# Two heads of an attention taken together in 64-query tiles, with unrolled steps

## The edit

The two heads of a step share a tile: 64 queries of head 0 and 64 of head 1 stand in the 128 columns of the weights, block-diagonal with zeros, so that one matmul against the keys of both heads (on 64 partitions each) gives both heads' scores. There are nine tiles a step, i + 1 blocks of 64 keys wide, where there were five a head. The scores of step n + 1 are made while the probabilities of step n are transposed. All steps are unrolled. The gate is multiplied into the normalization instead of into v and M. GpSimd takes over the splits of v, M, the output's low part and w1, and the minimum in phi; the first keys are loaded on ScalarE's DMA queue.

```diff
-            def scores(n, a, i):
-                used = {(0, 3): 1, (0, 4): 3, (1, 0): 4, (1, 1): 5, (1, 3): 6, (1, 4): 8}.get((a, i))
-                if used:
-                    pe.wait_ge(exp_done, 1 + n * 10 + used)
-                banks = [(i % 3, 0, PW[i])] if i < 4 else [(1, 0, HALF), (2, HALF, HALF)]
-                for bank, k0, w in banks:
-                    for x, y in PASSES:
-                        m = pe.matmul(ps[:, bank, 0:w], qT[x][:, i * P:(i + 1) * P], kT[a][y][:, k0:k0 + w],
...
+            def scores(n, i):
...
+                freed = {3: 0, 4: 1, 5: 2, 6: 3, 7: 5, 8: 6}.get(i)
+                if freed is not None:
+                    pe.wait_ge(exp_done, tiles(n, freed))
+                at, w = score_place(i), (i + 1) * D
+                pieces = ((0, w),) if w <= 512 else ((0, SPLIT), (SPLIT, w))
+                for k0, k1 in pieces:
+                    for x, y in PASSES:
+                        pe.matmul(ps_flat[:, at + k0:at + k1], qT[x][:, i].rearrange("p a r -> p (a r)"),
+                                  kT[y][:, k0:k1], start=(x, y) == PASSES[0],
+                                  stop=(x, y) == (0, 0) and k1 != w)
+                pe.matmul(ps_flat[:, at + i * D:at + w], identb[:, :], maskb[:, 0:D], start=False, stop=True)\
+                    .then_inc(s_done, 1)
...
+            def prob_transposes(n, i):
+                pe.wait_ge(prob_normed, tiles(n, i))
+                if i == 0:
+                    pe.wait_ge(ph_lo, n + 1)
+                elif i == 8:
+                    pe.wait_ge(pt_lo, evicted(n, i - 1))
+                elif i > 1:
+                    pe.wait_ge(pt_lo, evicted(n, i - 2))
+                for part, (j0, j1) in enumerate(parts(i)):
+                    to = prob_place(i, part).rearrange("p j a r -> p j (a r)")
+                    for j in range(j0, j1):
+                        m = pe.transpose(to[:, j - j0], prob[i][:, j * P:(j + 1) * P], ident[:, :])
+                m.then_inc(t_done, 1)
...
+            def step(n):                                   # TensorE
+                more = n + 1 < STEPS
+                prob_transposes(n, 0)
+                prob_transposes(n, 1)
+                w_products(n, 0)
+                for i in range(2, NT):
+                    if more:
+                        scores(n + 1, i - 2)
+                    prob_transposes(n, i)
+                    if not more:
+                        w_products(n, i - 1)
+                    elif i in (4, 6, 8):
+                        w_products(n, i // 2 - 1)
+                if more:
+                    scores(n + 1, 7)
+                    w_products(n, 4)
+                    scores(n + 1, 8)
+                if n + 2 < STEPS:
+                    k_transposes(n + 2)
+                recall(n, 0)
+                attend(n, 0)
+                if more:
+                    w_products(n, 5)
+                if n + 2 < STEPS:
+                    q_transposes(n + 2)
+                if more:
+                    w_products(n, 6)
+                    w_products(n, 7)
+                recall(n, 1)
+                if more:
+                    phi_transposes(n + 1)
+                    w3_transposes(n + 1)
+                attend(n, 1)
...
+            def step(n):                                   # GpSimd
+                more = n + 1 < STEPS
+                if more:
+                    phi_min(n + 1)
+                values(n)
+                memory(n)
+                if n:
+                    output_lo(n - 1)
+                if more:
+                    z_products(n + 1)
+                    normalize(n + 1, False)
+                    phi_norm(n + 1)
+                if n % 2:
+                    w1_chunk(n // 2)
+                if more:
+                    normalize(n + 1, True)
...
+            def normalize(n, late):
+                hp, _ = step_of(n)
+                pool.wait_ge(rowinv_made, 2 * n + (2 if late else 1))
+                for i in range(EARLY, NT) if late else range(EARLY):
+                    t = prob[i][:, 0:(i + 1) * D]
+                    pool.tensor_scalar(t, t, rowinv[:, i:i + 1], rest_pair[:, hp:hp + 1], ALU.mult, ALU.mult)\
+                        .then_inc(prob_normed, 1)
+
+            def values(n):
+                pool.wait_ge(ld_v, (n + 1) * 64)
+                if n == 0:
+                    pool.wait_ge(v_padded, 1)
+                else:
+                    pool.wait_ge(u_done, 2 * n)
...
+            def step(n):                                   # VectorE
+                more = n + 1 < STEPS
+                prob_rest(n, 0)
+                prob_rest(n, 1)
+                if more:
+                    maxima(n + 1, 0)
+                if n:
+                    sum_rows(n - 1, 1)
+                for i in range(2, NT):
+                    prob_rest(n, i)
+                    if more:
+                        maxima(n + 1, i - 1)
+                    if i == 2 and more:
+                        phi_sum(n + 1)
+                    if i == 5 and more:
+                        phi_norm(n + 1)
...
+                    if i == 7 and more:
+                        invert_rowsums(n + 1, False)
+                if more:
+                    maxima(n + 1, NT - 1)
+                    invert_rowsums(n + 1, True)
+                if n + 2 < STEPS:
+                    k_rest(n + 2)
...
+                sum_rows(n, 0)
+                if n + 2 < STEPS:
+                    q_rest(n + 2)
+                if more:
+                    w_rest(n)
+                    ph_rest(n + 1)
+                    w3_rest(n + 1)
```

More of the change, by code:

```diff
@@ L54, in memory_attention_two_moe_kernel, with tiles, blocks, parts @@
     LAST = S - 4 * P
-    HALF = S // 2
-    LR = 96
+    NT = S // D
+    SPLIT = 256
     SCALE = 1.0 / 8.0
[L58 to L75, removed]
+    assert D == 64 and NT == 9 and CT * P == C and NCH * NC == T
+    def tiles(n, i=NT - 1):
+        return NT * n + i + 1
+    def blocks(i):
+        return i // 2 + 1
+    def parts(i):
+        return ((0, blocks(i)),) if blocks(i) <= 3 else ((0, 3), (3, blocks(i)))
+    PARTS = sum(len(parts(i)) for i in range(NT))
+    def evicted(n, i=NT - 1, part=-1):
+        every = sum(len(parts(t)) for t in range(i))
+        return PARTS * n + every + (len(parts(i)) if part < 0 else part + 1)
+    def score_place(i):
+        return (0, 512, 1024, 0, 512, 1024, 0, 1024, SPLIT)[i]
+    EARLY = 5
     ctx = ExitStack()
@@ L103, in memory_attention_two_moe_kernel @@
-        pT = [t[:, O_PT:O_PT + QT * S].rearrange("p (j s) -> p j s", j=QT) for t in ht]
+        O_PT = WIDE
+        O_W3 = O_PT + 3 * 2 * S
+        O_Q = O_W3 + F
+        O_PH = O_Q + 2 * S
+        O_V = O_PH + S
+        O_M = O_V + QT * P
+        HTW = O_M + P
+        ht = [sb("ht_hi", [P, HTW], f32r), sb("ht_lo", [P, HTW], f32r)]
+        assert O_PT + 2 * FT * NC <= HTW and FT * T <= HTW
+        O_K = 3 * F
+        w_cmb = [t[:, 0:WIDE] for t in ht]
+        pT = [t[:, O_PT:O_PT + 6 * S].rearrange("p (j a s) -> p j a s", j=3, a=2) for t in ht]
@@ L162, in memory_attention_two_moe_kernel, with tokens, attended, k_bank @@
         v4 = v_sb[:, :].rearrange("p (a j d) -> p a j d", a=2, j=QT)
-        def two_banks(b, rows=slice(0, P)):
-            return ps[rows, b:b + 2, 0:HALF]
+        W_BANK, T_BANK, U_BANK = 3, 4, 6
+        U_FLAT = U_BANK * 512 + SPLIT
+        def tokens(bank, rows=slice(0, P)):
+            return ps_flat[rows, bank * 512:bank * 512 + S]
+        def attended(rows):
+            return ps_flat[rows, U_FLAT:U_FLAT + S]
+        def k_bank(n):
+            return U_BANK if n == 1 else T_BANK
+        def q_bank(n):
+            return U_BANK if n == 0 else T_BANK
+        def w3_bank(n, h):
+            return (3, 2)[h] if n == 0 else h
+        def prob_place(i, part):
+            j0, j1 = parts(i)[part]
+            bank = T_BANK + (1 if i == 8 and part else i % 2)
+            at = bank * 512 + (0 if i == 8 else j0 * P)
+            return ps_flat[:, at:at + (j1 - j0) * P].rearrange("p (j a r) -> p j a r", a=2, r=D)
+        def prob_home(x, i, part):
+            j0, j1 = parts(i)[part]
+            if part == 0:
+                return pT[x][:, j0:j1, :, i * D:(i + 1) * D]
+            at = i * D - 3 * P
+            return pT[x][:, 2, :, at:at + (j1 - j0) * D].rearrange("p a (j r) -> p j a r", r=D)
+        def keys_of(x, j, a, q0, q1):
+            if j < 3:
+                return pT[x][:, j, a, q0:q1]
+            shift = 3 * P if j == 3 else 4 * P - 3 * D
+            return pT[x][:, 2, a, q0 - shift:q1 - shift]
         ld_const = sem("ld_const")
@@ L334, in step @@
[L334 to L347, removed]
@@ L356, in _ @@
+                if n % 2 == 0:
+                    c = n // 2
+                    if c:
+                        sp.wait_ge(wa_lo, c)
+                    load_stage(1, moe_w1[c * P:(c + 1) * P, :])
+                if n + 2 < STEPS:
```

(279 more changed lines are left out.)

732 lines of the change are left out of this document (247 added, 485 removed).

## What the kernel has to compute

```python
scores = q @ k.T / 8, causal;  a = softmax(scores);  local = a @ v       # B, H, S, D = 2, 8, 576, 64
q_p = phi(q)                                    # phi(x) = where(x > 0, x, exp(x) - 1) + 1
mem = (q_p @ M_prev) / (q_p . z_prev + 1e-6);  g = sigmoid(beta)
x = (g * mem + (1 - g) * local)                 # to (1152, 512)
x = (((x @ w1) * (x @ w2)) @ w3) @ w_out        # inner width 1024
out = sum over e of p[:, e] * (relu(x @ w1[e]) @ w2[e])    # 4 experts, width 1024, p normalized
```

## The kernel as it stood

| | before |
|---|---|
| time, median of 3 runs | 787.84 us (786.82 to 789.91) |
| span of the profiled execution | 783.2 us |
| TensorE matmul busy | 746.9 us (95%) |
| TensorE weight load busy | 677.4 us (86%) |
| VectorE busy | 340.9 us (44%) |
| ScalarE busy | 272.1 us (35%) |
| GpSimd busy | 116.9 us (15%) |

### Its profile

How to read it: one execution, slowest core, us unless ns; L and a number is a source line. 1 busy time by engine, 2 the same in 40 slices (tenths; PEclk the granted TensorE clock), 3 DMA queues, 4 the chain that set the end, 5 groups by cost and what they waited for, 6 DMA issues and landing times.

```text
span 783.2 us, 11318 instructions
## 1 busy us (share of the span) xinstructions
PE 746.9 (95%) x4184; PEld 677.4 (86%) x4184; DVE 340.9 (44%) x614; ACT 272.1 (35%) x571; POOL 116.9 (15%) x137
## 2 busy tenths in 40 slices
PE   4789899999989999999999999999999999999998
PEld 3678777777779999999999888998889988899886
DVE  6788888878874221222342222422214222152111
ACT  4667767777662221221332201322003220042100
POOL 3255555455530000002000000000000000000000
PEclk9899999999999999999999999999999999999999
DMA  4431232122231000000330110301203002010011
GB/s 132 132 88 40 57 96 68 32 89 67 64 94 41 1 1 1 1 1 4 104 107 1 55 54 0 107 0 38 69 0 107 0 28 79 0 54 0 22 44 54
DMA packets 44171, 37.87 MB, mean 48 GB/s; under 512 B 32752, under 2 KB 33776, under 8 KB 44144
## 3 DMA queue, kind: packets, MB, share of 16 engines
q1 hardware_dynamic: 44144, 37.52, 16.3%
HBM read 35.15 MB, written 2.36 MB: 48 GB/s over the span
## 4 chain that ended last, share of the span: by engine, by line
PE 86%; DVE 5%; issue 3%; ACT 3%; SPq 1%; DMA 1%; DVEq 0%; POOL 0%; ACTq 0%; POOLq 0%
PE ps L1155 26%; PE ps L1166 25%; PE ps L1110 13%; PE ps L1123 6%; PE ps L991 4%; PE ps L950 3%; PE ps L938 3%; PE ps L965 2%; PE ps L931 2%; DVE ht_lo L661 1%; DVE negmax L740 1%; DVE wb_lo L661 1%; PE ps L1007 1%; ACT wb_hi L469 1%; ACT acc L513 1%
## 5 line engine op out<-in xcount | busy, mean ns | idle before, releaser
L639 ACT ACTIVATE ht_hi<-ps 128x384 fp32r<-128x384 f32 x96 | 47.3, 492 | 233.4 <-PE ps L1155 233.4
L1155 PE MATMUL ps<-xt_hi,wa_hi 128*128 128x384 f32 x384 | 128.3, 334 | 0.0
L1155 PE MATMUL ps<-xt_hi,wa_lo 128*128 128x384 f32 x384 | 128.3, 334 | 0.0
L1155 PE MATMUL ps<-xt_lo,wa_hi 128*128 128x384 f32 x384 | 128.3, 334 | 0.0
L1166 PE MATMUL ps<-wb_hi,ht_hi 128*128 128x512 f32 x288 | 112.1, 389 | 0.0
L1166 PE MATMUL ps<-wb_lo,ht_hi 128*128 128x512 f32 x288 | 112.1, 389 | 0.0
L1166 PE MATMUL ps<-wb_hi,ht_lo 128*128 128x512 f32 x288 | 112.0, 389 | 0.0
L901 DVE SCALAR_TENSOR_TENSOR ht_lo<-ps,ht_hi 128x384 fp32r<-128x384 f32 x96 | 53.4, 557 | 121.9 <-ACT ht_hi L639 121.9
L912 DVE SCALAR_TENSOR_TENSOR acc<-ps,dpe,acc 128x512 f32<-128x512 f32 x36 | 27.0, 751 | 154.1 <-PE ps L1166 154.1
L1155 PEld LDWEIGHTS ps<-xt_hi,wa_lo 128*128 128x128 f32 x384 | 72.1, 188 | 0.1
L1155 PEld LDWEIGHTS ps<-xt_lo,wa_hi 128*128 128x128 f32 x384 | 72.1, 188 | 0.1
(11 more groups left out here) (130 smaller groups left out, 1303.8 us busy)
## 6 DMA issues: line engine op xcount, KB each, us to landing
stage<-in_moe_w_dram SPq DMA_DIRECT2D x48, 512.0 KB, 3.6
out_dram<-acc SPq DMA_DIRECT2D x9, 256.0 KB, 2.0
q_sb<-in_q_dram SPq DMA_DIRECT2D x16, 128.0 KB, 2.3
k_sb<-in_k_dram SPq DMA_DIRECT2D x16, 128.0 KB, 2.3
v_sb<-in_v_dram SPq DMA_DIRECT2D x16, 128.0 KB, 2.2
stage<-in_moe_w_out_dram SPq DMA_DIRECT2D x3, 512.0 KB, 4.6
z_sb<-in_z_prev_dram SPq DMA_DIRECT2D x8, 64.0 KB, 3.9
acc<-in_moe_w_out_dram SPq DMA_DIRECT2D x1, 512.0 KB, 5.4
```

Source lines behind the costliest of these rows:

```text
L639: act.activation(ht[0][:, ff * T + t * NC:ff * T + (t + 1) * NC], ps[:, j % 4, 0:NC], ACT.Relu)\
L1155: m = pe.matmul(ps[:, j % 4, 0:NC], wa[x][:, c * F + ff * P:c * F + (ff + 1) * P], xt[y][:, c * T + t * NC:c * T + (t + 1) * NC], start=c ...
```

## On the chip

New time over old: 1.0419, so slower.

The kernel after takes 820.02 us (median of 4 runs, 819.20 to 821.22) against 787.88 us before: 1.0419 times as long, with a 95% interval of 1.0398 to 1.0440. The span of its profiled execution is 817.4 us, 34.2 us longer than before.

The account below looks back on a forecast made before the run. It took TensorE to limit the eight attention steps, with the experts untouched. Savings of 8 x 1.7 = 14 us, and 2 us from keys loaded on a second queue, gave 772 us, 757 to 789 in 8 of 10 cases.

Parts of the forecast that it names:

- 2 us off the start: Start of the kernel: keys loaded on a second queue save 2 us.
- I expect the waits to stay near 2 us, not to vanish: Attention steps: TensorE's waits, some 1.9 us a step before, stay near 2 us although VectorE's work crowds into the first half.
- VectorE's work in the first half of a step (13 us): First half of a step: VectorE's maxima and rests crowd there, some 13 us against 8 us of TensorE's work.
- What leaves TensorE: Each step: 1.3 us from fewer score and mask columns, 0.4 us from five fewer transposes of probabilities; 1.7 us together.
- GpSimd would have room: Each step: GpSimd gains some 5 us of copies, loses some 3 us; about 18 us in a step of 25.
- The prediction's other side: Steps: late probabilities behind in-order GpSimd, or VectorE's crowded half, add 3 us of waits a step: 798 us; slower 0.13.

## Looking back

### Why the prediction was wrong

The prediction, 772 us, took 1.7 us of TensorE's work out of each of eight steps and 2 us off the start, and left TensorE's waits as they were.

**The main cause: the order in which ScalarE and VectorE take two streams of tiles.** In each step a probability tile gets its high part on ScalarE and its rest on VectorE, and a score tile its maximum on VectorE and its exponential on ScalarE. The kernel before took maximum, then rest, so the high part ran beside the maximum and the rest beside the exponential. In the kernel after the rest of tile i stands on VectorE ahead of the maximum of score tile i - 1, and on ScalarE the exponential of that score tile stands right behind the high part of tile i; so the four follow one another across two engines, with neither working beside the other. That chain made the first half of a step 12.8 us long, in which TensorE worked for 6.9 us and VectorE for 8.3. With the old pairing alone put back (a score tile's maximum and exponential taken one tile later, the maximum ahead of the rest; the same instructions), the kernel fell from 820.0 to 799.0 us: 21 of the 32 us lost. VectorE's row alternates there almost as it did; what counts is that the maximum is there before ScalarE comes to its exponential. With only VectorE's two instructions turned round in the kernel before, that one rose from 788 to 844 us.

**The step that failed: "I expect the waits to stay near 2 us, not to vanish".** TensorE's waits grew from 1.9 to 6.1 us a step. The prediction summed VectorE's work in the first half of a step (13 us) and held it against TensorE's (8 us). These two numbers alone leave TensorE 5 us without work in each step; the prediction carried 2 us and named nothing that would fill the rest. Measured, the half took 12.8 us and TensorE waited for 5.9 of them. That the 13 us came so close is luck: VectorE worked for only 8.3 us in it, and a sum of busy times says nothing of two engines that wait for each other in turn. The order could have been read in the diff: on both engines the work on tile i of step n stands ahead of that on tile i - 1 of step n + 1, each half of it waiting for the other engine. From 60 to 220 us VectorE's rests waited 6.8 us for ScalarE's high parts before, and 36.8 us after (xcount | busy us, mean ns | idle before, releaser):

```profile
L661 DVE TENSOR_TENSOR ht_lo<-ps,ht_hi 128x512 fp32r<-128x512 f32 (+7 forms) x91 | 50.0, 561 | 8.4 <-ACT ht_hi L469 6.8 <-issue 0.3
```

```profile
L712 DVE TENSOR_TENSOR ht_lo<-ps,ht_hi 128x384 fp32r<-128x384 f32 (+3 forms) x87 | 41.0, 503 | 37.0 <-ACT ht_hi L535 36.8
```

**A second cost came with it: the clock.** After the long wait TensorE fell from its 2.4 to its 1.2 GHz level for a time. In the kernel after, the same kind of matmul on 512 columns took 0.48 and 0.39 us right behind a wait of 3.7 us, and 0.78 and 0.63 us two microseconds on; from 140.6 to 143.7 us the profile gives a granted clock of 0.50, the lower level (TensorE's instructions in order of time, with the idle time before them; then that stretch: length us, busy us of each engine, clock, DMA):

```profile
138.98 0.74 PE L1031 MATMUL ps<-ident,acc 128*128 128x128 f32 x5 [3.69 <-DVE ht_lo L712]
139.47 0.48 PE L994 MATMUL ps<-wb_hi,ht_lo 128*128 128x512 f32 x1
...
140.02 0.39 PE L994 MATMUL ps<-wb_hi,ht_hi 128*128 128x512 f32 x1
...
141.49 0.78 PE L994 MATMUL ps<-wb_hi,ht_lo 128*128 128x512 f32 x1
...
142.49 0.63 PE L994 MATMUL ps<-wb_hi,ht_hi 128*128 128x512 f32 x1
```

```profile
140.60:143.70 3.10, 3.10 (x11) 2.29 (x10) 1.52 (x3) 0.96 (x3) 3.10 (x5) 0.50 0.02 5
```

The six middle steps have a mean granted clock of 0.91, against 1.00 before. With the same 873 recorded matmuls TensorE was busy for 143.8 us in them, and for 137.2 us where most of the added waits were gone (clock 0.95): about 1.1 us a step. The Trainium skill, "TensorE: Matmul & The Clock Gate", section "What's actually happening", says that a monitor sets this gate by how busy TensorE has been; these rows agree with it.

**What leaves TensorE was right.** The prediction said 1.7 us a step for fewer columns of scores and masks and fewer transposes. With the pairing put back and one GpSimd product made earlier, TensorE's busy time fell from 146.5 to 137.2 us in six steps, 1.55 us a step, at a slightly lower clock. All of it went into waits: even then the steps took 157.6 us, as before (158.1 us).

**That GpSimd would have room was right by sum and wrong by place.** The prediction put it at about 18 us of a step of 25; its own terms (20.7 us in 40, so 13.8 in a step, plus 5, less 3) come to 15.8, and it was busy for 16.0 us of a step of 30. But the product of phi and z_prev came last in a row of splits, and VectorE, in order, stops for it in the middle of the first half. In the step read from the kernel after it was ready 1.7 us before VectorE came to it. With GpSimd's new low parts made twice the kernel took 837.7 us, 17.7 more, and once the pairing was mended, this wait was the next limit: the product made earlier gave some 4 us more (794.6 us), while without the pairing the same move gave nothing (821.2 us). The Trainium skill, "GPSIMD Engine Reference", section "4.1 Engine selection", puts GpSimd at about half of VectorE's speed for elementwise work with two inputs; here the output's low part took 1.41 us on GpSimd and 0.75 us on VectorE before, which agrees.

**The start was forecast 2 us shorter and became 12.6 us longer**, 7.9 us when the shorter last step is set against it: all nine score tiles of the first step now lie ahead of it. The chain of rests and maxima is not the main cause, since the start still took 61.3 us with the pairing mended. The granted clock from 20 to 60 us was 0.79, against 0.91 before. In that step of the trace TensorE waits once for 5.1 us for a rest, with two splits of w_out (1.23 and 1.24 us) in VectorE's row, and for 1.2 us for keys that stand on SyncE's queue behind other loads. The gated product lost 4.1 us; TensorE waits there once, 3.2 us, for the last piece of w2, where the like wait before was 0.6 us. No run isolated these two, so their causes are read from the trace only and stay open; they are what is left of the loss (9.5 us of the span) when the pairing is mended and the product made earlier. The prediction's other side, GpSimd or VectorE adding 3 us of waits a step, pointed the right way at 798 us, but it had neither the chain nor the clock in it.

### What to carry to other kernels

When two engines work on two streams of tiles in turn, write down for each pair of neighbouring instructions which of them can run at the same time; an order in which every instruction waits for the other engine's last one makes the sum of both engines' work the length of the stage. In a profile this shows as two engines, both well under full, each of which waits for the other as often as there are tiles. Work handed to an engine with idle time still stands in its queue: look at what another engine takes from that queue next, and put that first; then see in the profile what it runs beside.

### What was not expected of the hardware

TensorE's slower clock can weigh as much as the added waits. In the kernel before with its pairing taken out, six steps took 206.0 us, not 158.1; TensorE was busy in them for 171.2 us, not 146.5, with the same matmuls, at a mean granted clock of 0.88. So about half of the 47.9 us was waiting and half (24.7 us) slower work behind the waits.

A small VectorE instruction took several times as long when a GpSimd subtraction was under way. With the pairing mended and the product of phi and z_prev made earlier, VectorE's addition on 128x10 elements took 1.26 to 1.27 us in each of the six steps, against 0.17 us with the pairing alone; each time it began some 0.2 us after GpSimd's subtraction for the output's low part and ended with it. With GpSimd's low parts made twice, an addition on 128x4 elements took 2.29 and 2.32 us beside the second subtraction for w1, and in the kernel after 0.99 and 0.89 us beside the only one, where it took 0.17 us with no such subtraction beside it. No run isolates the cause: the rows show that the two instructions ended together.
